# Where the second MLP's weights are split, and when the last first-MLP tile is copied out, in a fused mix, MLP, MLP kernel

## The diff under test

POOL makes both parts of the weights `w_in`, one piece in each of tiles 3 to 10, each after PE has finished block 10 of its tile. ACT's share of it is gone. The raw pieces have eight slots of their own at the start of `raw`; all four chunks are loaded at once, and the raw `w_out`, which takes the same space, is loaded after the last piece is split and tile 13 is stored. At the end of phase one, ACT and DVE copy tile 15 out ahead of `step2_start(2)`, where it stood behind. PE's wait for that copy, ahead of the second phase's loop, is taken out.

```diff
+W2_FIRST_TILE = 3
...
         def w2_raw(c, q):
-            o = F2 * D + (c % 2) * 2 * CW + q * CW
+            o = (2 * c + q) * CW
             return raw[:, o:o + CW]
...
             sp.wait_ge(wo1_lo, 6)
-            sp.dma_start(raw[:, 0:F2 * D].rearrange("p (f d) -> p f d", f=F2), wo2_v).then_inc(wo2_in, 16)
-            load_w2(0)
-            load_w2(1)
+            for c in range(F2 // CH):
+                load_w2(c)
...
             store_y1(TILES - 3)
-            for c in range(2, F2 // CH):
-                sp.wait_ge(w2_lo, 2 * (c - 1))
-                load_w2(c)
+            sp.wait_ge(w2_lo, 2 * F2 // CH)
+            sp.dma_start(raw[:, 0:F2 * D].rearrange("p (f d) -> p f d", f=F2), wo2_v).then_inc(wo2_in, 16)
...
             for c in range(F2 // CH):
                 for q in range(2):
+                    pool.wait_ge(w2_in[c], 3 * 16)
+                    pool.wait_ge(val_up, (W2_FIRST_TILE + 2 * c + q) * F1 + TPOS + 2)
+                    nc.gpsimd.tensor_copy(w2h[:, c, q, :], w2_raw(c, q)).then_inc(w2_hi, 1)
                     pool.wait_ge(w2_hi, 2 * c + q + 1)
...
-            def split_w2(c, q):
-                act.wait_ge(w2_in[c], 3 * 16)
-                nc.scalar.activation(w2h[:, c, q, :], w2_raw(c, q),
-                                     ACT.Copy).then_inc(w2_hi, 1)
...
-                        if split and n < 2 * F2 // CH:
-                            split_w2(n // 2, n % 2)
...
+                output1_hi(t, u)
                 if last:
                     step2_start(2)
-                output1_hi(t, u)
...
+                output1_lo(t, u)
                 if last:
                     step2_start(2)
-                output1_lo(t, u)
...
             up2(0, 0, 4)
-            pe.wait_ge(acc_free, 2 * TILES + 4)
```

More of the change, by code:

```diff
@@ L398, in step1, with segment1 @@
                     transposed_hi(t + 1, 1 - u, b, b + 1)
-            def segment1(t, u, last=False, split=False, extra={}):
+            def segment1(t, u, last=False, extra={}):
                 for n in range(F1):
@@ L482, in _ @@
                 segment1(i * 2 + 1, 1)
-            segment1(TILES - 2, 0, split=True)
+            segment1(TILES - 2, 0)
             segment1(TILES - 1, 1, last=True)
```

## The program it belongs to

```python
def reference(**kwargs):
    ...
    attn_out = _attn_ref(**attn_kwargs)     # 7-tap mix over tokens, softmaxed weights per head
    B, S, D = attn_out.shape
    x = attn_out.reshape(B * S, D)
    x = _moe_ref(x=x, **moe_kwargs)         # (sigmoid(x @ w_gate) * (x @ w_val)) @ w_out, 1536 hidden
    return _moe2_ref(x=x, **moe2_kwargs)    # h = x @ w_in; (h * cos(h)) @ w_out, 2048 hidden
```

## Where the time went without the edit

| what | us |
|---|---|
| median of 3 runs (1303.27 to 1304.48) | 1304.37 |
| the profiled execution's own time | 1302.94 |
| its span in the profile | 1300.8 |
| PE busy | 1265.8 (97%) |
| DVE busy | 892.6 (69%) |
| ACT busy | 728.7 (56%) |
| POOL busy | 391.9 (30%) |

### Its profile

How to read it: one execution, slowest core, us unless ns; L and a number is a source line. 1 busy time by engine, 2 the same in 40 slices (tenths; PEclk the granted TensorE clock), 3 DMA queues, 4 the chain that set the end, 5 groups by cost and what they waited for, 6 DMA issues and landing times.

```text
span 1300.8 us, 19218 instructions
## 1 busy us (share of the span) xinstructions
PE 1265.8 (97%) x6376; PEld 1094.9 (84%) x6376; DVE 892.6 (69%) x1337; ACT 728.7 (56%) x1331; POOL 391.9 (30%) x301
## 2 busy tenths in 40 slices
PE   2999999999999999999999999999999999999998
PEld 2788888888888888888877899999999999999998
DVE  8887787778877787778854655665555655665554
ACT  2354344444444344444445777777777777777776
POOL 5700000000000000000213555555555555555555
PEclk8999999999999999999999999999999999999999
DMA  8311110101011110100110100011101100011100
GB/s 233 125 59 37 49 47 32 54 30 54 24 54 45 39 54 24 54 30 24 57 49 25 50 23 27 36 36 36 36 24 36 36 22 26 36 36 36 36 1 25
DMA packets 16501, 57.29 MB, mean 44 GB/s; under 512 B 1636, under 2 KB 5346, under 8 KB 16352
## 3 DMA queue, kind: packets, MB, share of 16 engines
q1 hardware_dynamic: 16480, 57.01, 12.7%
HBM read 38.13 MB, written 18.87 MB: 44 GB/s over the span
## 4 chain that ended last, share of the span: by engine, by line
PE 91%; DVE 6%; issue 2%; ACT 1%; DMA 1%; SPq 0%; DVEq 0%; ACTq 0%
PE up L703 52%; PE acc L742 14%; PE acc L741 7%; PE acc L720 3%; PE acc L718 3%; PE acc L719 3%; PE acc L721 3%; PE acc L722 3%; DVE gl L581 1%; DVE mixed L504 1%; DVE hid L572 1%; PE acc L738 1%; DVE tap_b L500 1%; DVE tap_a L500 1%; PE up L749 1%
## 5 line engine op out<-in xcount | busy, mean ns | idle before, releaser
L328 POOL TENSOR_TENSOR gl<-hid,gh 128x512 fp32r<-128x512 f32 x256 | 329.3, 1287 | 259.0 <-ACT gh L431 259.0
L703 PE MATMUL up<-xT,w1h 128*128 128x512 f32 x1152 | 386.0, 389 | 0.0
L607 DVE SCALAR_TENSOR_TENSOR hid<-up,turns 128x512 f32<-128x512 f32 x256 | 176.9, 691 | 237.8 <-ACT turns L420 231.5
L703 PE MATMUL up<-xT,w1l 128*128 128x512 f32 x768 | 298.9, 389 | 0.0
L395 ACT ACTIVATE gh<-hid 128x512 fp32r<-128x512 f32 x192 | 121.4, 633 | 260.4 <-DVE hid L572 260.4
L703 PE MATMUL up<-xT,w2h 128*128 128x512 f32 x768 | 260.5, 393 | 3.0 <-DVE outs L548 3.0
L703 PEld LDWEIGHTS up<-xT,w1h 128*128 128x128 f32 x1152 | 216.2, 188 | 45.2
L420 ACT ACTIVATE turns<-up 128x512 int32<-128x512 f32 x256 | 154.3, 603 | 156.5 <-PE up L703 156.4
L572 DVE TENSOR_TENSOR hid<-hid,up 128x512 f32<-128x512 f32 x192 | 131.8, 686 | 103.0 <-PE up L703 101.5
L703 PE MATMUL up<-xT,w2l 128*128 128x512 f32 x512 | 201.4, 393 | 0.0
L321 POOL TENSOR_TENSOR w2l<-raw,w2h 128x512 fp32r<-128x512 f32 x8 | 13.2, 1655 | 590.4 <-ACT w2h L345 590.4
(11 more groups left out here) (82 smaller groups left out, 1585.1 us busy)
## 6 DMA issues: line engine op xcount, KB each, us to landing
xs<-in_x_dram SPq DMA_DIRECT2D x14, 960.0 KB
first_mlp_out<-outs SPq DMA_DIRECT2D x16, 768.0 KB, 3.3
xT<-first_mlp_out SPq DMA_DIRECT2D x16, 768.0 KB, 4.2
out_dram<-outs SPq DMA_DIRECT2D x16, 384.0 KB, 2.3
raw<-in_moe_w_out_dram SPq DMA_DIRECT2D x1, 1536.0 KB, 7.3
tapw<-in_weight_gen_dram SPq DMA_DIRECT2D x1, 1456.0 KB, 11.4
raw<-in_moe_w_out_dram SPq DMA_DIRECT2D x3, 384.0 KB, 8.6
raw<-in_moe_w_in_dram SPq DMA_DIRECT2D x4, 256.0 KB, 4.7
```

The lines of the kernel that those rows point to most:

```text
L328: nc.gpsimd.tensor_tensor(gl[:, r, :], hid[:, r, :], gh[:, r, :], ALU.subtract).then_inc(lo2, 1)
L607: nc.vector.scalar_tensor_tensor(hid[:, r, :], up[:, f % 4, :], QUARTER, turns[:, f % 2, :], op0=ALU.add, op1=ALU.subtract).then_inc(frac_ ...
L703: ins = nc.tensor.matmul(dst, w, xT[:, parity, part, :], start=n == 0, stop=n == len(passes) - 1)
```

## Measured

New time over old: 0.9954, so close to no change.

The changed kernel takes 1298.37 us (median of 5 runs, 1297.49 to 1298.72) against 1304.37 us for the kernel before (5 runs, 1303.27 to 1304.83). The ratio is 0.9954, 95% interval 0.9943 to 0.9966: 6.0 us faster, where 4.8 were forecast. The profiled execution took 1298.69 us with a span of 1296.9, so against the profiled execution of before (1302.94 and 1300.8) it gains only 4.25, and 3.9 in the span. That the median gained more than the profiles show is part of what the experiments had to explain.

What follows compares the result with a forecast made beforehand. PE sets the pace nearly everywhere, except for holes in tile 14 and between the phases. Gains there of 3.0 + 1.8 = 4.8 us take 1304.37 to 1299.6 us, range 1298.0 to 1301.8.

Steps and rivals of the forecast that it cites:

- Tile 14: Phase one, tile 14: without ACT's copies and POOL's subtractions it takes 41.72 us like tile 13; gain 3.0 us.
- some seven blocks: Tile 14's mixing: each of some seven blocks costs DVE 1.09 us where it had 0.24 to give.
- POOL's pieces in eight tiles: Tiles 3 to 10: POOL's sixteen instructions cost 0; rival that POOL holds DVE there, 1317 us, chance 0.04.
- the idle behind block 10: Tiles 3 to 10: DVE's idle of 1.32 us in a block hides the cost of POOL's piece.
- lateness of about 3 us: Tiles 3 to 10: POOL's holds decide only if DVE enters the next tile's mixing over 3 us late.
- The DMAs: Early loads and raw `w_out` behind tile 13's store: PE waits for none; cost 0, cover over 50 us.
- The two idles between the phases: Between the phases: PE idles 1.5 and 1.35 us, released by `prod_of` of blocks 1 and 2; gain 1.8 us.
- The removed wait of PE: Ahead of phase two's loop: removing PE's wait costs nothing and saves nothing, the copy being long out by 713.85.
- The clock: Between the phases: PE keeps 2.4 GHz through both idles; all of the 1.8 us gain there needs it.
- So I take it as kept: Between the phases: clock taken as kept, since 2.34 us idle in tile 14 left it at 1.00, though 3.02 did not.
- the rival of chance 0.11: Between the phases: the clock falls all the same; gain between 3.1 and 4.4 us, 1300.0 to 1301.3; chance 0.11.
- The sum: Whole kernel: 3.0 + 1.8 = 4.8 us gained, 1304.37 - 4.8 = 1299.6 us.

## Looking back

### Why the prediction was right, and where it missed

*Tile 14: right.* Forecast 3.0 us, measured 3.06 (599.32 - 596.26), with no idle and the subtraction at 0.69 us. One reading in it is off: "some seven blocks" were five, the L581 from 634.21 to 650.84; the 3.0 us came from the transposes and doesn't rest on it. That POOL alone caused it, and not ACT's copies, was argued ahead and is shown by the run in which those copies stay.

*POOL's pieces in eight tiles: cost 0, right, and for a wider reason than given.* The forecast bounded a piece by 2.76 us; it took 2.0 (0.61 and 1.30), since the copy met only a DVE instruction that isn't held. The reason given was the idle behind block 10. The run with pieces in the mixing shows that this place wasn't needed for one piece, which can stand among DVE's mixing too. The forecast's guess that lateness of about 3 us is borne fits the run with four pieces a tile, where DVE was stretched by 4.1 us in a tile and PE lost 0.7.

*The DMAs: right.* The second `w_out` was issued at 629.09 and landed in 8.8 us; nobody waited for it.

*The two idles between the phases: right in place and releaser, a little too long.* Forecast 1.5 and 1.35 us, measured 1.39 and 1.04, both ended by `prod_of` of blocks 1 and 2. PE restarted 5.17 and 7.64 us after A, where 5.27 and 7.78 were forecast; the second idle was shorter mainly because block 5 took 1.43 us with its restart, and 1.13 were reckoned. Where the clock is kept the gain is 1.87 us for 1.8 forecast. The removed wait of PE plays no part in the traces.

*The clock: this step failed.* "So I take it as kept" was wrong for the profiled execution: the clock fell behind the second idle, and the hand-over gained 0.38 us, which was the rival of chance 0.11. It was kept in other executions of the same kernel. Half of the argument, that the idle of 2.34 us in tile 14 had left the clock at 1.00, rested on one execution; another one with the same idle lost it.

*The sum: 4.8 forecast, 6.0 measured.* The missed term is mainly the clock in the kernel before. Its hole in tile 14 lost the clock in some executions, 1.6 us in the one that was profiled, and 16 of its 45 runs have a mean clock that none of 49 runs without the hole has. The change removes that loss too. The run that fills the hole and leaves the rest alone lowers the median by 0.9 us, an interval that just reaches no change; with 3.06 and 1.87, and 0.34 outside the span, that makes 6.2, beside 6.0 and 5.7 (1303.93 - 1298.19) measured. Its terms come from different runs, and some vary: the 1.87 holds only where the clock is kept, with 0.38 where it fell, and the kernel before loses 1.2 us more in some executions between the phases. So the split is not proved to better than half a microsecond or so. That the number came out close owes something to luck: the clock step was wrong by 1.5 us in the profiled execution, and the loss in tile 14 and the 0.34 us, neither of them forecast, went the other way.

*Left open.* What decides, at the same idle, whether the clock falls; what shortens a run by 0.34 us outside its span; and why the first 109 us of the span vary (108.25 to 109.83 over all profiles).

### What to carry to other kernels

When two engines slow each other, find the stretch in which the first one has no slack, and keep the second one's work out of it or spread it thin there. Eight subtractions in one tile cost nothing behind the mixing, and one piece a tile cost nothing among it; four pieces among it cost 0.7 us a tile and the old order 3.06. When a copy is moved ahead to free a buffer sooner, look which product is now behind it, because that is the next wait: weaving both took 2.3 us more out of the hand-over than the move itself. And price an idle of TensorE of some two microseconds as the idle plus a chance of losing the clock behind it, from several executions and not from one profile.

### What the runs showed of the hardware

The granted clock fell from 2.4 to 1.2 GHz behind an idle of 3.02 us in all five profiles that have it. Behind an idle of 2.35 us it fell in one profile and it stayed behind 2.31 to 2.34 us in three. Behind two idles of 1.39 and 1.04 us, 1.4 us of matmuls apart, it fell in two profiles and stayed in five. By the granted mean PE then ran at half rate for 3.4 us in most of these and for 6.8 us in two. A stretch of 3.4 us cost 1.5 to 1.6 us where PE had no other wait.

A GpSimd copy 128x512 took 0.61 us beside a VectorE product that reads PSUM and SBUF (0.69 us, not stretched), but a VectorE sum with both inputs in SBUF took 1.25 us beside such a copy, where it takes 0.96. The Trainium skill states, in "SBUF — State Buffer", section "Who interferes with whom", that a VectorE instruction with at most one SBUF input, outside its two-port modes, doesn't contend with GpSimd. The trace agrees with it in the first of the two rows; the sum in the second has two SBUF inputs, so that sentence doesn't cover it.
